# Second layer of a fused attention and two-layer MoE kernel: down products of both token halves in seven-product block form, output summed in DRAM

**Profiler page.** How to read it: one execution, slowest core, us unless ns; L and a number is a source line. 1 busy time by engine, 2 the same in 40 slices (tenths; PEclk the granted TensorE clock), 3 DMA queues, 4 the chain that set the end, 5 groups by cost and what they waited for, 6 DMA issues and landing times.

```text
span 819.1 us, 14051 instructions
## 1 busy us (share of the span) xinstructions
PE 807.5 (99%) x4888; PEld 769.1 (94%) x4888; DVE 662.9 (81%) x1104; ACT 277.7 (34%) x509; POOL 579.7 (71%) x646
## 2 busy tenths in 40 slices
PE   8999999999999999999999999999999999999998
PEld 8889999999999998998899999999999999999997
DVE  4799968888888869985877877977977887887876
ACT  3586643333333334641222222222222322322321
POOL 3899996959687848982998568568559559559500
PEclk9999999999999999999999999999999999999999
DMA  9812002100010101101002101101100111110004
GB/s 349 326 41 78 27 26 27 53 26 27 26 52 26 50 29 46 52 2 52 26 27 70 52 1 52 52 6 67 52 15 38 52 33 39 52 50 4 27 1 154
DMA packets 17347, 44.81 MB, mean 55 GB/s; under 512 B 4608, under 2 KB 7040, under 8 KB 17280
## 3 DMA queue, kind: packets, MB, share of 16 engines
q1 hardware_dynamic: 16992, 43.27, 15.1%
q10 hardware_dynamic: 288, 0.65, 0.2%
HBM read 40.76 MB, written 3.16 MB: 54 GB/s over the span
## 4 chain that ended last, share of the span: by engine, by line
PE 90%; DVE 5%; issue 2%; DMA 2%; SPq 1%; ACT 0%; DVEq 0%
PE bank L720 30%; PE bank L722 29%; PE bank L721 29%; DMA ring<-qkv 2%; DVE probs L1280 1%; PE bank L699 1%; DVE out_acc L1506 0%; DVE h_raw L1474 0%; DVE x_all L1300 0%; PE bank L649 0%; PE bank L669 0%; DVE wd_raw L1384 0%; DVE x_lo L352 0%; DVE x_sum L348 0%; DVE h_raw L1372 0%
## 5 line engine op out<-in xcount | busy, mean ns | idle before, releaser
L720 PE MATMUL bank<-x_hi,w_hi 128*128 128x384 f32 x784 | 263.5, 336 | 1.4 <-issue 0.7
L722 PE MATMUL bank<-x_lo,w_hi 128*128 128x384 f32 x784 | 262.5, 335 | 0.0
L721 PE MATMUL bank<-x_hi,w_lo 128*128 128x384 f32 x784 | 262.4, 335 | 0.0
L504 POOL TENSOR_TENSOR w_lo<-w_raw,w_hi 128x256 fp32r<-128x256 f32 x196 | 159.2, 848 | 4.7 <-ACT w_hi L914 2.6
L720 PEld LDWEIGHTS bank<-x_hi,w_hi 128*128 128x128 f32 x784 | 147.2, 188 | 6.4 <-issue 3.6
L721 PEld LDWEIGHTS bank<-x_hi,w_lo 128*128 128x128 f32 x784 | 147.2, 188 | 2.9
L722 PEld LDWEIGHTS bank<-x_lo,w_hi 128*128 128x128 f32 x784 | 147.2, 188 | 0.0
L515 POOL TENSOR_TENSOR wd_raw<-wd_raw 128x256 f32<-128x256 f32 x76 | 60.5, 817 | 119.7 <-DMA wd_raw<-wd 118.2
L720 PE MATMUL bank<-h_hi,wd_hi 128*128 128x384 f32 x398 | 134.3, 337 | 4.1 <-issue 1.7
L722 PE MATMUL bank<-h_lo,wd_hi 128*128 128x384 f32 x398 | 133.3, 335 | 0.0
L721 PE MATMUL bank<-h_hi,wd_lo 128*128 128x384 f32 x398 | 133.2, 335 | 0.0
(11 more groups left out here) (105 smaller groups left out, 1180.9 us busy)
## 6 DMA issues: line engine op xcount, KB each, us to landing
w_raw<-wu SPq DMA_DIRECT2D x28, 512.0 KB, 4.3
ring<-qkv SPq DMA_DIRECT2D x23, 512.0 KB, 9.2
wd_raw<-wd SPq DMA_DIRECT2D x22, 512.0 KB, 3.5
p_row<-p_rows SPq DMA_DIRECT2D x8, 192.0 KB, 4.8
out_t<-x_all SPq DMA_DIRECT2D x4, 384.0 KB, 2.4
out<-out_acc SPq DMA_DIRECT2D x5, 256.0 KB, 2.0
ring<-qkv ACTq DMA_DIRECT2D x1, 512.0 KB, 7.5
y_first<-t_y_decay SPq DMA_DIRECT2D x1, 256.0 KB, 8.2
```

What stands on the lines that cost most here:

```text
L504: nc.gpsimd.tensor_tensor(w_lo[c % 2][:, WS[ws], :, :], w_block(c, ws), w_hi[c % 2][:, WS[ws], :, :].bitcast(F32), ALU.subtract).then_inc( ...
L720: pe.matmul(dst, s_hi, m_hi, start=first, stop=False, skip_group_check=True)
L721: pe.matmul(dst, s_lo, m_hi, start=False, stop=False, skip_group_check=True)
L722: return pe.matmul(dst, s_hi, m_lo, start=False, stop=last, skip_group_check=True)
```

**Old kernel.**

| | us |
|---|---|
| median of 3 runs | 821.48 |
| lowest, highest | 820.89, 821.48 |
| the profiled execution's own time | 820.89 |
| its span, first to last instruction | 819.1 |
| PE, PEld busy | 807.5, 769.1 |
| DVE, POOL, ACT busy | 662.9, 579.7, 277.7 |

**Computes.**

```python
x = attn_out                     # decayed linear attention, as 1536 tokens x 512
x = moe(x)                       # first layer, gated, 512 -> 1536 -> 512
# second layer, E = 4 experts, D = 512, F = 1024:
p = domain_probs / (domain_probs.sum(-1, keepdims=True) + 1e-9)
out = zeros((1536, 512))
for e in range(4):
    h = maximum(x @ w1[e], 0.0)
    out += p[:, e:e + 1] * (h @ w2[e])
```

**Patch.** Seven block products for both halves, sums in DRAM.

Every unit but the first of each half becomes heavy, 42 down matmuls of 384 columns where a plain unit had 36 of 512. `out_acc` and the plain tiles go; the second output tensor goes, and `x_all[1]` holds the sums of j = 1. `x_all[j]` no longer collects all steps: ScalarE overwrites its first eight blocks in each unit (`post_part`), VectorE adds the other six, and when the 14 tiles of a unit are in, GpSimd issues a transfer of the whole `x_all[j]` (128 partitions x 12 KB) that adds it to `out_t[j]` in DRAM. There are 27 such transfers, and for the last unit of each half four of a quarter each. Before a half's first sums are added, SyncE stores its start (`store`). ScalarE's first overwrite of a unit waits for the transfer of the same half's previous step.

```diff
-CHANGE = ((0, 0, 0, 2, 2, 2, 2), (0, 0, 0, 2, 2, 2, 2), (2, 2, 2, 2, 1, 1, 2), (0, 0, 1, 1, 1, 1, 1))
-
-PLAIN, HEAVY = (1, 2, 2, 2, 2, 2, 0), (2, 2, 0, 1, 2, 0, 2)
-
-TILES2 = [3, 4, 5, 0, 1, 2]
+CHANGE = ((0, 0, 0, 2, 2, 2, 2), (0, 0, 0, 2, 2, 2, 2), (2, 2, 2, 2, 2, 2, 2), (0, 0, 2, 2, 2, 2, 2))
+
+STEADY = (2, 2, 2, 2, 2, 2, 2)
+
+QUADRANTS = ((8, 0, 1), (10, 0, 0), (12, 1, 1), (14, 1, 0))
 
...
 def heavy(q):
 
-    return UNITS2[q - Q1][1] == 0 and q != Q1
+    return UNITS2[q - Q1][0] > 0
 
 
 def down_tiles(q):
 
-    return T1N if q == Q1 else PARTS if heavy(q) else T2N
+    return PARTS if heavy(q) else T1N
 
...
+            def store(q):
+                j = UNITS2[q - Q1][1]
+                sp.wait_ge(posted, down_first(q + 1))
+                sp.dma_start(out_t[j], x_all[j][:, :, :, :]).then_inc(stored[j], 16)
...
+            load_p(0, 1)
             load_wd(D1 + 1)
-            for f in range(2, F2):
-                load_w(F1 + f)
+            load_w(F1 + 2)
+            store(Q1)
+            load_w(F1 + 3)
+            load_wd(D1 + 2)
+            for f in range(3, F2):
+                if f < F2 - 1:
+                    load_w(F1 + f + 1)
                 load_wd(D1 + f)
+                if f == 3:
+                    store(Q1 + 3)
                 if f % NE == 0:
-                    load_p(f // NE)
-            for parts, half, a in ((8, 0, 1), (10, 0, 0), (12, 1, 1), (14, 1, 0)):
-                sp.wait_ge(posted, down_first(NQ - 2) + parts)
-                c = slice(2 * half, 2 * half + 2)
-                sp.dma_start(out_t[:, c, a, :], x_all[0][:, c, a, :]).then_inc(stored, 16)
-            for i in range(T2N):
-                t = TILES2[i]
-
-                halves = 2 if i == T2N - 1 else 1
-                for half in range(halves):
-                    o = slice(DM // halves * half, DM // halves * (half + 1))
-                    sp.wait_ge(posted, down_first(NQ - 1) + i + half + 1)
-                    sp.dma_start(out[t][:, o], out_acc[:, t, o]).then_inc(stored, 16)
-            sp.wait_ge(stored, 16 * (4 + T2N + 1))
+                    load_p(f // NE, 0)
+                    load_p(f // NE, 1)
+            for j in range(J):
+                sp.wait_ge(stored[j], 16)
+                sp.wait_ge(added[j], 16 * (F2 - 2 - j + len(QUADRANTS)))
...
+            def add_parts(q):
+
+                f, j = UNITS2[q - Q1]
+                if f == 1 + j:
+                    pool.wait_ge(stored[j], 16)
+                else:
+                    pool.wait_ge(added[j], 16 * (f - 1 - j))
+                if f < F2 - 1:
+                    pool.wait_ge(posted, down_first(q + 1))
+                    nc.gpsimd.dma_start(out_t[j], x_all[j][:, :, :, :], accum_op=ALU.add,
+                                        max_dma_last_dim=6 * KB).then_inc(added[j], 16)
+                    return
+                for parts, half, a in QUADRANTS:
+                    pool.wait_ge(posted, down_first(q) + parts)
+                    c = slice(2 * half, 2 * half + 2)
+                    nc.gpsimd.dma_start(out_t[j][:, c, a, :], x_all[j][:, c, a, :], accum_op=ALU.add).then_inc(added[j], 16)
 
...
+            for f in range(4, F2):
+                split_w_hi(F1 + f)
+                add_parts(Q_OF[(F1 + f - 2, 0)])
+                split_w_lo(F1 + f)
+                if f < F2 - 1:
+                    sum_w(F1 + f + 1)
+                add_parts(Q_OF[(F1 + f - 2, 1)])
                 split_wd(D1 + f)
+            for q in range(NQ - 4, NQ):
+                add_parts(q)
...
-                f, s = UNITS2[q - Q1][0], i % 2
+                (f, j), s = UNITS2[q - Q1], i % 2
                 d = D1 + f
                 _, xs, ws, first, _ = DOWNS[i // 2]
+                g = GROUP_OF[xs]
                 pe.wait_ge(wd_ready, wd_count(d, i // 2))
-                pe.wait_ge(hid_split[GROUP_OF[xs]], part_round(f) + 1)
+                if xs == "A22":
+                    pe.wait_ge(a22_split, part_round(q) - RP + 1)
+                else:
+                    pe.wait_ge(hid_split[g], part_round(q) + 1)
                 pe.wait_ge(posted, n - 1)
                 c = slice(P * s, P * s + P)
+                hi, lo, b = (h5_hi, h5_lo, HS[xs] - 5) if j and g == 3 else (h4_hi, h4_lo, HS[xs])
                 mm = three(bank[6 + s][:, 0:TB], wd4_hi[d % 2][:, WS2[ws], c], wd4_lo[d % 2][:, WS2[ws], c],
-                           h4_hi[:, HS[xs], :], h4_lo[:, HS[xs], :], first, True)
-                mm.then_inc(down_done, 1)
...
-                               h2_lo[v][t // SPB][:, c], wd2_hi[d % 2][:, v, o], wd2_lo[d % 2][:, v, o], v == 0, v == 1)
+                           hi[:, b, :], lo[:, b, :], first, True)
                 mm.then_inc(down_done, 1)
...
             for q in range(Q1 + 1 + len(CHANGE), NQ):
-                tiles = HEAVY if heavy(q) else PLAIN
-                unit(q, n=n, tiles=tiles)
-                n += sum(tiles)
-            last = DOWN1 + len(JOBS2) - 1
-            for m in range(n, last):
+                unit(q, n=n, tiles=STEADY)
+                n += sum(STEADY)
+            for m in range(n, DOWN1 + len(JOBS2)):
                 down2(m)
-            for half in range(2):
-                tile2(NQ - 1, T2N - 1, last, half, 2)
...
+            def a22_hi(q):
+                act.wait_ge(hid2_ready, inner_count(q) + 2)
+                if heavy(q - 1):
+                    act.wait_ge(down_done, down_first(q - 1) + 8)
+                elif q == Q1 + 3:
+                    act.wait_ge(down_done, down_first(q - 2) + 8)
+                nc.scalar.activation(h4_hi[:, HS["A22"], :], c22[:, 0, :], ACT.Copy).then_inc(a22_hi_ready, 1)
...
+            def post_part(q, first, last):
+                f, j = UNITS2[q - Q1]
+                for i in range(first, last):
+                    n, s = down_first(q) + i, i % 2
+                    _, _, _, _, (half, a) = DOWNS[i // 2]
+                    act.wait_ge(down_done, n + 1)
+                    if i == 0:
+                        act.wait_ge(posted, n)
+                        if f == 1 + j:
+                            act.wait_ge(stored[j], 16)
+                        else:
+                            act.wait_ge(added[j], 16 * (f - 1 - j))
+                    nc.scalar.activation(x_all[j][:, 2 * half + s, a, :], bank[6 + s][:, 0:TB], ACT.Copy).then_inc(posted, 1)
 
...
-            def unit_plain(q):
-                f, s = UNITS2[q - Q1][0], q % 2
+            def unit_heavy(q):
                 copy_up(q, "M1", m1)
-                hidden_hi4(f, 3)
+                hidden_hi4(q - 1, 2)
+                hidden_hi4(q - 1, 3)
                 copy_up(q, "M6", u2)
-                act.wait_ge(c11_ready, q + 1)
-                act.wait_ge(down_done, tiles_before(D1 + f - 1))
-                relu_hi(q, 0, 0, bank[3 * s + 2][:, 0:TB])
+                if q > Q1 + 4:
+                    post_part(q - 1, 0, 4)
                 copy_up(q, "M7", u3)
-                act.wait_ge(c22_ready, q + 1)
-                relu_hi(q, 1, 1, c22[:, 0, :])
-                act.wait_ge(up_done, up_count(q, "M4"))
-                relu_hi(q, 0, 1, bank[3 * s][:, 0:TB])
-                act.wait_ge(c12_ready, q + 1)
-                relu_hi(q, 1, 0, bank[3 * s + 1][:, 0:TB])
-
-            def unit_heavy(q):
-                f = UNITS2[q - Q1][0]
+                hidden_hi4(q, 0)
                 if q > Q1 + 4:
-                    copy_up(q, "M1", m1)
-                copy_up(q, "M6", u2)
-                hidden_hi4(f, 0)
-                copy_up(q, "M7", u3)
-                hidden_hi4(f, 2)
-                hidden_hi4(f, 1)
+                    post_part(q - 1, 4, 8)
+                a22_hi(q)
+                hidden_hi4(q, 1)
 
...
+            def post2(q, first, last):
+
+                j = UNITS2[q - Q1][1]
+                for i in range(first, last):
+                    n, s = down_first(q) + i, i % 2
+                    _, _, _, _, (half, a) = DOWNS[i // 2]
+                    dve.wait_ge(down_done, n + 1)
+                    to = x_all[j][:, 2 * half + s, a, :]
+                    dve.wait_ge(posted, n if i in (0, 8) and i == first else n - 1)
+                    nc.vector.tensor_tensor(to, bank[6 + s][:, 0:TB], to, ALU.add).then_inc(posted, 1)
 
...
-            def unit_plain(q, n):
-                f = UNITS2[q - Q1][0]
-                hidden_lo4(f, 1)
-                post2(n)
-                hidden_lo4(f, 2)
-                post2(n + 1, 2)
-                hidden_lo4(f, 3)
-                post2(n + 3, 2)
-                c11(q)
-                post2(n + 5, 2)
-                lo11(q)
-                c22_sum(q)
-                post2(n + 7, 2)
-                lo22(q)
-                post2(n + 9, 2)
-                lo21(q)
-                c12(q)
-
-            def unit_heavy(q, n):
-                f = UNITS2[q - Q1][0]
-                lo12(q - 1)
-                post2(n, 4)
+            def unit_heavy(q):
```

(213 more changed lines are left out.)

233 lines of the change are left out of this document (75 added, 158 removed).

**Estimate beforehand.** TensorE was taken to bound the second layer: 821.5 - 15.5 (down products) + 2 (VectorE stalls) + 2 (waits at the end) + 2 (last transfer) = 812 us, range 806 to 822.

**Outcome.** The edit cost 12.9% of the run time.

The changed kernel takes 927.63 us (median of 4 runs, 925.63 to 928.62), the kernel before 821.3 (median of 4): a ratio of 1.1292, 95% interval 1.1273 to 1.1312. It is slower by 106 us, where 812 us was forecast.

A forecast was written before the change was run, and what follows sets the result against it.

The forecast's parts named there:

- What bounds, and TensorE's work: Second layer: TensorE sets the time; heavy down units cost 7.3 us for 8.3, 1.0 us for each of 15: -15.5 us.
- 18 forecast: Second layer, ScalarE's work: it goes to about 18 us a step, called harmless.
- VectorE's spacing, "+2 us of small stalls": VectorE's operations in second-layer steps: less slack than before, so small stalls were allowed for at +2 us.
- about 44 operations of 0.55 us: VectorE's work per second-layer step: about 44 operations for 43 before, near 0.55 us each.
- 25 was forecast: VectorE's busy time in a second-layer step: 25 us of 29.3, or 85%.
- The adding transfer, "10 to 12 us, it fits, narrowly": 1.5 MB transfer to DRAM: 10 to 12 us, against about 14.6 us until the same half's first overwrite.
- The strongest other way: Adding transfer takes 18 us, 27 units wait 3 to 4 us each, near 900 us; slower by over 0.2%: 0.16.
- The end, "+2 us of waits, +2 us for the last transfer": Last unit: four tiles cover its hidden sums and splits, +2 us; last store becomes GpSimd's adding transfer, +2 us.

**Why the prediction was wrong.**

The forecast was 812 us; the kernel took 927.6 us, against 821.3 before: slower by 106 us. A step here is one of the 16 of the second layer; eleven regular ones are compared.

**What bounds, and TensorE's work: right.** 36 matmuls of 512 columns against 42 of 384 was put at 1.0 us a step (15 times that is 15 us; the forecast's sum has 15.5). The matmuls of a step come to 168 x 0.1735 = 29.15 us of work, for steps of 30.2 us before. With plain stores by SyncE in place of the adding transfers (the sum over the steps left out), and GpSimd held back while VectorE splits, a step averaged 29.58 us: 0.6 us of the 1.0 a step. ScalarE, at 15.9 us a step for 18 forecast, was harmless.

**VectorE's spacing, "+2 us of small stalls": the step that failed.** It was priced by count, about 44 operations of 0.55 us, as if no other engine could touch their length. The main cause of the 106 us lies here: in each step a VectorE subtraction with both inputs in SBUF starts while GpSimd issues a transfer, and stays held while GpSimd runs the seven subtractions for the low parts of the weights (w_lo) directly behind. It takes 6.1 us for 0.55. TensorE idles 5.5 us in that step, and then runs some 6.6 us at half clock (1.2 for 2.4 GHz), where 16 matmuls cost 2.3 us more. Together a step is 37.5 us for 30.2, and eleven of them make 79.8 of the 106 us; a twelfth holding falls ahead of them.

The runs bear it out. With the adding transfers replaced by plain ones that GpSimd issues in the same places, the subtraction was still held 5.7 us and the kernel took 910.1 us (one run), so it is not the addition. With plain stores issued by SyncE the kernel took 835.5 us. With everything left in place, and only GpSimd waiting behind its issue until VectorE had done its subtractions, it took 863.0 us. With the issue one place earlier, ahead of the instruction that forms the weights' high parts (w_hi) and for which the w_lo wait, the holding was 3 us and the kernel took 862.6 us (one run). Nor is it the issue alone: in the changed kernel itself, subtractions that start in each step's second issue, behind which GpSimd has nothing to run for over a microsecond, take their usual 0.55 us.

The Trainium skill, "SBUF — State Buffer", section "Who interferes with whom", says that a VectorE instruction with two SBUF inputs contends with a GpSimd instruction that reads SBUF, and that the later of the two is blocked until the first is done. The trace agrees where VectorE does not start in an issue: 0.88 us for 0.55 between subtractions of GpSimd, 2.04 behind a w_hi. Behind an issue the measurement goes further: one VectorE instruction was passed by seven GpSimd instructions, and held to the end of the last. What ends the holding is read from traces; no run tested it alone, and GpSimd's spans are rough. VectorE was let in at the first place where a GpSimd instruction had to wait for the one ahead: at once behind w_hi when that came right after the issue (3.06 us), behind the third of four weight subtractions (3.78 us), and here only at the end of the seven. How long GpSimd's instructions overlap does not explain it: behind an adding issue they last 1.2 us and start 0.7 apart, behind a plain one they last 0.75 and hardly overlap, and VectorE was held either way. Nor did it happen every time: with GpSimd waiting behind its first issue, a subtraction that started in its second one was held in six of the eleven steps, and in two took its usual 0.95 us. The mechanism stays open.

**The same contention without any issue.** With plain stores by SyncE and no issue on GpSimd, subtractions of 2.05 and 1.49 us in place of 0.55 and 0.87, beside GpSimd's w_hi and w_lo, cost a wait of 1.2 us a step; making GpSimd start w_hi later took the time from 835.5 to 822.7 us. VectorE was busy 28 us a step, where 25 was forecast, but that by itself delayed nothing.

**The adding transfer, "10 to 12 us, it fits, narrowly": right.** It landed in 11.1 us, and no wait in the steps was for it. The strongest other way, transfers too slow for their buffer and a time near 900 us, came close in time by luck, not in cause. That other cause was hidden behind the first one, though: with the issue moved behind the w_lo subtractions the long holding went, but ScalarE waited up to 7.9 us for the transfer, 51.8 us in all, and the kernel took 901.0 us.

**The end, "+2 us of waits, +2 us for the last transfer": mis-sized.** From the start of the last matmul to the end it took 14.5 us for 2.9. The last quarter's issue comes 6.4 us after GpSimd was free, behind nothing that the profile names, and it lands 5.7 us later. With the same transfers plain, still by GpSimd, the part of the span from the last step's start on was 9.8 us shorter: the addition is the price there. TensorE's own waits behind the last up product add 5.6 us for 1.4.

**The entry: not forecast.** Up to the first regular steps, the kernel with plain stores and GpSimd held back was 5.5 us behind the one before, with one wait of 2.9 us behind VectorE's additions; nothing was put down for that. (The changed kernel was 13.1 us behind there, as the first holding falls into it.) With it and the end, even that kernel only drew level: 822.7 against 822.0 us.

**What to carry to other kernels.**

Price a VectorE operation with two SBUF inputs not by its mean but by what GpSimd runs beside it; before a GpSimd-issued transfer is put into a tuned order, look at what follows it directly, and at which VectorE operation can start in it. A wait on the engine with slack can be worth more than its length: one more semaphore wait on GpSimd gave 65 us here, 13 in the kernel with plain stores; and moving the issue by one place in GpSimd's list, with no wait added, gave 65 us too. A TensorE wait of 5.5 us is not the whole bill when the granted clock falls behind it.

**What was not expected of the hardware.**

- A VectorE subtraction (0.55 us) that starts in the 1.2 us of a GpSimd transfer issue was held 6.1 us, through seven GpSimd instructions (5.70 with a plain transfer). VectorE got in at the first gap between two of GpSimd's instructions. Directly behind an adding issue these overlapped by some 0.4 us, behind a plain one by at most 0.07.
- Waits of 5.5 us were followed by a granted clock of 0.50 for some 6.6 us; with waits of 1.9 to 2.2 us (the issue ahead of w_hi) the clock fell in four of eleven steps; after waits of 1.2 us in regular steps the clock stayed at 1.00.
- 1.5 MB from SBUF to DRAM: 11.1 us adding by GpSimd, 6.3 plain by GpSimd, 7.2 plain by SyncE; 384 KB: 6.4, 2.9 and 2.5. The issue took GpSimd 1.2 us adding, 0.8 plain.
